# Moving weight and input splits to later steps, and reordering the last step, in a gated scan with two MLPs

### What does this kernel compute?

```python
f = lower_bound + (1 - lower_bound) * sigmoid(f_logit)
h[t] = f[t] * h[t-1] + (1 - f[t]) * x[t]            # scan over the tokens
x1 = leaky_relu(h @ w_in1, 0.01) @ w_out1           # first MLP
g  = where(x1 @ w_in2 > 0, x1 @ w_in2, exp(min(x1 @ w_in2, 0)) - 1)
out = g @ w_out2                                    # second MLP (ELU)
```

### Which lines change?

Three edits. (1) In the first pair of the second MLP, the split of the last block's `w_in` goes from step p = 0 to p = 4, that of the last block's `w_out` from p = 1 to p = 6, and the four splits of the next pair's input go from p = 3, 4, 5, 6 to p = 3, 5, 6, 7. (2) In the last step TensorE makes S1*T1 (the product into `c_ps`) before A12*B21, and ScalarE takes its snapshot before `one_minus21`. (3) In the last step block 11 of the ELU is made as relu(h) - relu(1 - exp(h)), with the second term on ScalarE, in place of VectorE's min/add and the following max/add.

```diff
+    X_AT = (3, 5, 6, 7)
@@ scalar
+            def one_minus11(s):
+                sc.wait_ge(exp11, in_mlp(s))
+                nc.scalar.activation(e[:, 0, cols(s)], e[:, 0, cols(s)], ACT.Relu, bias=1.0, scale=-1.0).then_inc(em11_last, 1)
@@ scalar last_step
                 snap1(s)
+                snap5(s)
                 one_minus21(s - 1)
-                snap5(s)
                 snap2(s)
                 split_w(s - 1)
                 split21(s - 1)
                 from_hidden11(s)
+                one_minus11(s)
                 from_hidden_w(s)
@@ extra, on scalar and on vector
-                if r == PAIRS and p == 0:
+                if r == PAIRS and p == 4:
                     split_w_in(2 * H - 1)
-                if r == PAIRS and p in (0, 1):
-                    split_w_out(2 * H - 2 + p)
+                if r == PAIRS and p in (0, 6):
+                    split_w_out(2 * H - 2 + p // 6)
@@ scalar extra (vector the same)
+                elif r == PAIRS:
+                    if p in X_AT:
+                        split_x(r + 1, X_AT.index(p) + 1)
                 elif r + 1 < R and p >= 3 and p < 7:
                     split_x(r + 1, p - 2)
@@ vector
+            def act11_last(s):
+                ve.wait_ge(em11_last, 1)
+                nc.vector.scalar_tensor_tensor(out=e[:, 0, cols(s)], in0=c[:, 0, cols(s)], scalar=0.0, in1=e[:, 0, cols(s)],
+                                               op0=ALU.max, op1=ALU.subtract).then_inc(elu11, 1)
@@ vector last_step
-                expm1_11(s)
-                act11(s)
+                act11_last(s)
@@ tensor last_step
                 product(s, A11, B11, a, True).then_inc(m1_done, 1)
+                pe.wait_ge(c12_ready, s)
+                product(s, S1, T1, c_ps, True).then_inc(m5_done, 1)
                 pe.wait_ge(c11_ready, s)
                 product(s, A12, B21, b_ps, True).then_inc(m2_done, 1)
-                pe.wait_ge(c12_ready, s)
-                product(s, S1, T1, c_ps, True).then_inc(m5_done, 1)
```

More of the change, by code:

```diff
@@ L223, in bass_gated_scan__leaky_mlp__elu_mlp @@
         em11, em_w, em21 = sem("em11"), sem("em_w"), sem("em21")
+        em11_last = sem("em11_last")
         elu11, elu_w, elu21 = sem("elu11"), sem("elu_w"), sem("elu21")
@@ L915, in extra @@
                         t_sums(r + 1, 2 * p - 1)
-                    if 3 <= p < 7:
+                    if r == PAIRS:
+                        if p in X_AT:
+                            split_x(r + 1, X_AT.index(p) + 1)
+                    elif 3 <= p < 7:
                         split_x(r + 1, p - 2)
```

### What does the profiler show before the change?

One profiled execution on the slowest core, in us unless ns is written; L12 is line 12 of the kernel. 1 busy time (PEld: TensorE's weight loads), 2 busy tenths in 40 slices (PEclk: granted clock), 3 DMA queues, 4 the chain that ended last, 5 costly groups with the idle time before them and its releaser, 6 DMA issues.

```text
span 1005.8 us, 12438 instructions
## 1 busy us (share of the span) xinstructions
PE 998.9 (99%) x4374; PEld 821.2 (82%) x4374; DVE 817.5 (81%) x1066; ACT 615.3 (61%) x949; POOL 48.1 (5%) x69
## 2 busy tenths in 40 slices
PE   9999999999999999999999999999999999999998
PEld 5888888888888888888888888888888888888886
DVE  7574888788788788788889888888888888888785
ACT  5765545535545644556676666766676767666664
POOL 0231110000000000022200000000000000000000
PEclk9999999999999999999999999999999999999999
DMA  6403100300300200103130110010011011001001
GB/s 200 154 21 104 59 5 1 124 1 1 125 1 1 95 31 1 61 13 104 43 115 1 33 52 1 1 57 27 1 42 42 1 43 42 0 1 42 1 1 42
DMA packets 24830, 42.41 MB, mean 42 GB/s; under 512 B 2240, under 2 KB 18624, under 8 KB 24768
## 3 DMA queue, kind: packets, MB, share of 16 engines
q1 hardware_dynamic: 24192, 41.36, 12.1%
q10 hardware_dynamic: 576, 0.26, 0.1%
HBM read 29.16 MB, written 12.45 MB: 41 GB/s over the span
## 4 chain that ended last, share of the span: by engine, by line
PE 96%; DVE 3%; DMA 1%; ACT 0%; issue 0%; SPq 0%; DVEq 0%
PE y_ps L1066 17%; PE y_ps L1067 17%; PE y_ps L1068 17%; PE a_ps L1058 8%; PE a_ps L1059 8%; PE a_ps L1057 8%; PE c_ps L1057 4%; PE c_ps L1058 4%; PE c_ps L1059 4%; PE b_ps L1058 2%; PE b_ps L1059 2%; PE b_ps L1057 2%; PE a_ps L1088 1%; PE a_ps L1089 1%; PE a_ps L1090 1%; DMA x_in<-xT 1%
## 5 line engine op out<-in xcount | busy, mean ns | idle before, releaser
L1066 PE MATMUL y_ps<-g_hi,w_out_hi 128*128 128x506 f32 (+1 forms) x760 | 296.4, 390 | 0.3
L1067 PE MATMUL y_ps<-g_lo,w_out_hi 128*128 128x506 f32 (+1 forms) x760 | 296.1, 390 | 0.0
L1068 PE MATMUL y_ps<-g_hi,w_out_lo 128*128 128x506 f32 (+1 forms) x760 | 296.0, 389 | 0.0
L1066 PEld LDWEIGHTS y_ps<-g_hi,w_out_hi 128*128 128x128 f32 x760 | 143.3, 189 | 33.2 <-DVE g_lo L858 2.2
L1068 PEld LDWEIGHTS y_ps<-g_hi,w_out_lo 128*128 128x128 f32 x760 | 143.3, 189 | 29.1
L1067 PEld LDWEIGHTS y_ps<-g_lo,w_out_hi 128*128 128x128 f32 x760 | 143.3, 189 | 28.7
L526 ACT CAST g_hi<-e 128x1012 fp32r<-128x1012 f32 (+1 forms) x87 | 91.0, 1045 | 102.4 <-DVE e L844 101.2
L1058 PE MATMUL a_ps<-x_lo,w_in_hi 128*128 128x506 f32 (+1 forms) x352 | 137.2, 390 | 0.0
L1059 PE MATMUL a_ps<-x_hi,w_in_lo 128*128 128x506 f32 (+1 forms) x352 | 137.1, 390 | 0.0
L1057 PE MATMUL a_ps<-x_hi,w_in_hi 128*128 128x506 f32 (+1 forms) x352 | 136.9, 389 | 0.0
L858 DVE TENSOR_TENSOR g_lo<-e,g_hi 128x1012 fp32r<-128x1012 f32 (+1 forms) x87 | 105.4, 1212 | 6.8 <-ACT g_hi L526 1.8
(11 more groups left out here) (108 smaller groups left out, 1477.4 us busy)
## 6 DMA issues: line engine op xcount, KB each, us to landing
w_in_raw<-w_in SPq DMA_DIRECT2D x32, 128.0 KB, 2.7
mid<-result SPq DMA_DIRECT2D x8, 506.0 KB, 3.3
x_in<-mid SPq DMA_DIRECT2D x4, 1012.0 KB, 5.8
outT<-result SPq DMA_DIRECT2D x8, 506.0 KB, 3.5
f_in<-f_logitT SPq DMA_DIRECT2D x6, 506.0 KB, 4.8
x_in<-xT SPq DMA_DIRECT2D x6, 506.0 KB, 5.8
result<-w_out SPq DMA_DIRECT2D x8, 256.0 KB, 5.0
w_out_raw<-w_out SPq DMA_DIRECT2D x8, 256.0 KB, 2.9
```

Of the source, the lines that this page charges most:

```text
L1066: nc.tensor.matmul(out, w_out_hi[:, p, at], hi, start=(p == 0 and j == 0), stop=False)
L1067: nc.tensor.matmul(out, w_out_hi[:, p, at], lo, start=False, stop=False)
L1068: last = nc.tensor.matmul(out, w_out_lo[:, p, at], hi, start=False, stop=(p == H - 1 and j == 1))
```

### What were the times without the change?

| what | value |
|---|---|
| median of 3 runs | 1008.49 us |
| the profiled execution | 1008.66 us, span 1005.8 us, granted clock 1.0 |
| PE busy | 998.9 us (99%), 4374 matmuls |
| DVE busy | 817.5 us (81%) |
| ACT busy | 615.3 us (61%) |
| chain that ended last | PE 96%, DVE 3%, DMA 1% |
| start of matmul after matmul in the steady part | 0.23 us |
| PEld idle before `down12`'s first weights in step 40 (517.68 us) | 0.56 us, released by DVE g_lo L858 |
| DVE min/add of block 11, L810, in the last step (991.76 us) | 0.42 us |
| PEld idle before `down12` of the step before, in the last step (991.29 us) | 0.34 us, released by DVE g_lo L858 |

### What did the forecast say?

The prediction took TensorE, 99% busy, to bound the kernel, so that only its waits could be won. From 1008.49 us it took 0.8 for steps 40 and 41 and 0.45 for the last step: about 1007.2 us, range 1006.2 to 1008.4.

### Faster or slower?

| | before | after |
|---|---|---|
| median of 18 runs | 1008.63 us (1007.62 to 1009.78) | 1007.04 us (1005.6 to 1008.03) |
| profiled execution | 1008.66 us, span 1005.8 us | 1006.76 us, span 1004.7 us |
| PE busy / matmuls | 998.9 us / 4374 | 997.2 us / 4374 |
| DVE busy | 817.5 us | 817.7 us |
| ACT busy | 615.3 us | 616.3 us |

The account below looks back on a forecast made before the run.

Parts of the forecast that it names:

- TensorE bounds the kernel, and only its waits can be won: Whole kernel: TensorE is 99% busy and no matmul is removed; the waits near the change are small.
- Steps 40 and 41 are each 0.4 to 0.5 us too long: Steps 40 and 41: 0.49 and 0.40 us too much behind VectorE's weight splits; moving these wins 0.8 us.
- The new places have room: Moved splits: each stands where an input split of up to 1.2 us stood, or beside a narrow one, in 10.20 us steps.
- The exchanged products win little: Last step: the 0.42 us wait goes, but TensorE arrives sooner at the next, set by the unmoved second snapshot; little won.
- Block 11's min/add off VectorE: Last step: VectorE's 0.42 us leaves the way to the wide split, the 0.52 us wait before down12 goes; step wins 0.45.
- The other side: Three steps lose 0.5 us each, the exchange delays block 11's sum, nothing won: about 1009.2 us; no chance of its own.

### Why was the prediction right?

The predicted time was 1007.2 us (1006.2 to 1008.4); measured were 1007.04 us against 1008.63 before, ratio 0.9983 (0.9977 to 0.9989). The main cause: in the first two steps of the second MLP (steps 40 and 41; a step is one block of d_ff for one pair of token tiles) VectorE worked through weight splits first and delivered the split activations too late to TensorE, which stood idle for 0.56 and 0.55 us. With the splits of the weights and inputs moved, and nothing else, these two steps went from 10.66 and 10.60 us to 10.20 each, 0.86 us, and the kernel took 1007.51 us against 1008.98 of the kernel before in that series.

Point by point:

- *TensorE bounds the kernel, and only its waits can be won.* Right: the matmuls are the same 4374, and the trace accounts for 1.24 us by distances between matmuls.
- *Steps 40 and 41 are each 0.4 to 0.5 us too long, and moving 1.08 us and 0.6 us of VectorE's work covers it; 0.8 us in all.* Measured 0.86. That each weight split caused its own step's loss was shown: with `w_in`'s moved and `w_out`'s left, step 40 fell to 10.20 and step 41 stayed at 10.63; with `w_out`'s moved and `w_in`'s left it was 10.65 and 10.20. The prediction did not name what made a split of 0.6 us enough to cost 0.40: step 41 also held 1.39 us of sums for the next inputs. That ScalarE's share of the splits was not the late part, its rounding in these steps shows: it stood idle for 0.61 and 0.56 us until VectorE had finished the activations.
- *The new places have room, for input splits of up to 1.2 us stood there in steps of 10.20.* Right, and only because the input splits moved too. With them left in place the step with the `w_in` split took 10.74 us and the one with the `w_out` split 10.35. Idle work added to free steps put the edge near 1.65 us: 1.4 us of it cost nothing, 1.7 us cost 0.05, 2.25 us cost 0.59, 2.85 us 1.1.
- *The exchanged products win little, since TensorE then waits for the second snapshot.* Right. (A snapshot is ScalarE's copy of a product out of PSUM, which the next product in that buffer waits for.) Alone the exchange took the last step from 16.37 to 16.34 us, and the wait of 0.42 us turned up one product later. The second snapshot waits for the product before it, which has the same place in either order: it began 2.95 us after the step's first matmul before and 2.94 with the exchange.
- *Block 11's min/add off VectorE takes 0.36 us of waiting away; 0.45 us for the whole step.* Alone it was worth 0.34 us, with the exchange 0.38 in one trace and 0.35 in another (16.37 to 16.02), so the exchange adds nothing that can be told from the spread of 0.06 us. The wait of 0.52 us had held the matmuls up by 0.36 us, and that came off: what was left of it in the changed kernel's trace, 0.19 us of idle weight load, held them up by 0.04. The term was 0.07 us or more too large, because the prediction added 0.09 us to the 0.36 without a wait that would give it, and none did.
- *The other side, moved splits that fill VectorE at p = 4, 6 and 7.* It did not happen, but it is a real mechanism: with the weight splits moved and the input splits left in place it cost 0.54 us at p = 4 and 0.15 at p = 6.

The sum, 1.25 us, agrees with the 1.24 us that the trace accounts for. That the medians differ by 1.59 us is no evidence of more: the interval goes from 1.1 to 2.3 us. The two executions of which the trace was taken both ran at 10.20 us a step in steps 24 to 39; how many of the others ran at 10.30 is not known, and it can move a total by 1.6 us. So it is in part luck that the median of 1007.04 lies so close to 1007.2: that of the kernel before alone went from 1008.63 to 1008.98 from one series to the next. The forecast is borne out by the distances and not by that agreement. In the chances, 0.84 was given to a change within 0.2%, where 0.17% lies.

The Trainium skill, in Perfetto Trace Analysis, section Identifying Performance Opportunities, says to find the gaps between the slices of the engine that is to be sped up and to determine what blocks it there. This case's trace agrees: the idle weight loads of 0.56 and 0.55 us, both released by VectorE, led to the 0.86 us. Its section Optimizing Scalar/DVE Operations says that work may be given to ScalarE where VectorE is saturated. Here that paid although VectorE was not saturated: it was 81% busy, ScalarE, 61% busy, took over block 11's term, and 0.34 us went.

### What carries over to other kernels?

Side work on a helper engine has an edge in each step, and the busy share does not give it: here VectorE could take about 1.65 us of side work per step of 10.2 or 10.3 us (1.4 us cost nothing, 1.7 us 0.05), and above that TensorE lost about one for one. What a step already holds counts: a split of 0.6 us cost 0.40 us in the step that also held 1.39 us of sums. Measure the edge with idle work in steps that have none, then lay the side work out one piece per step, and move the piece that already stood there too.

A wait that is filled or removed is won only if the next wait isn't set by the same source. Three matmuls, half of `down11`, put into a wait of 0.41 us, in front of the product that waits for the second snapshot, cost 0.45 us in one order of the work behind them and won 0.20 us in another; look at what releases the next two waits before moving work into the first.

### What did the runs show of the hardware?

The same steps took 10.20 us in some executions and 10.30 in others, in code that no kernel here changed. These are first matmuls into `b_ps` of steps 34 and 35 (508 columns), before and in the run with the moved splits alone:

```profile
442.46 0.39 PE L1057 MATMUL b_ps<-x_hi,w_in_hi 128*128 128x508 f32 x1
...
452.66 0.39 PE L1057 MATMUL b_ps<-x_hi,w_in_hi 128*128 128x508 f32 x1
```

```profile
442.60 0.39 PE L1064 MATMUL b_ps<-x_hi,w_in_hi 128*128 128x508 f32 x1
...
452.90 0.39 PE L1064 MATMUL b_ps<-x_hi,w_in_hi 128*128 128x508 f32 x1
```

The distances are 10.20 and 10.30 us: the 45 matmuls of a step follow each other every 0.227 us or every 0.229. The granted clock was 1.00 in this stretch in both. Of 14 traces, 10.20 us stands in four (before, the change twice, the half of `down11` alone), 10.30 in nine, and one (block 11 alone) went from 10.20 to 10.30 between the two pairs. Over the 16 steps of the two pairs this is at most some 1.6 us, more than the 1.24 us of the change. The instructions up to there do not decide it alone: the changed kernel and the three with a reordered last step are equal up to the last step, and of their five traces three have 10.20 and two 10.30; the three with a reordered last step ran on one chip and show 10.20 once and 10.30 twice. What does decide it is open. The same 508 columns took 10.30 us in the second MLP's last steps in every trace.

A second place that varies is in step 25, 350 us from the start, at a weight load for which the profile names no releaser. It was 0.43 us before, 0.57 after, and from 0.34 to 1.16 us in the 14 traces, the most in the run with the input splits left in place, all in code common to all kernels. One pair later, in step 33, the same instruction waited for 0.31 to 0.61 us in the same way.

```profile
351.37 0.19 PEld L1066 LDWEIGHTS y_ps<-g_hi,w_out_hi 128*128 128x128 f32 x1 [1.16 <-issue]
```

The traces show what it waited for. It is the first load of `down11` of a new pair, which waits until ScalarE has copied the sums of the pair before out of `y_ps`, and in all 14 traces, in step 25 as in step 33, it starts 0.06 to 0.08 us after the last of ScalarE's three copies has ended. In step 25 these copies stand behind an activation of the next pair's input, which waits for a transfer. In the run with 1.16 us:

```profile
347.87 1.05 ACT L431 ACTIVATE f_in<-f_in 128x1016 f32<-128x1016 f32 x1 [2.66 <-DMA f_in<-f_logitT]
...
349.76 1.53 ACT L569 COPY result<-y_ps 128x506 f32<-128x506 f32 x3
```

Where ScalarE had stood idle before that activation for 1.93 us the load waited for 0.43, for 2.08 us 0.57, for 2.66 us 1.16, and up to 1.72 us always 0.34: above that it is the landing of the input that moves the time, not VectorE. No run here moved the copies or the transfer. Both places are why single times in this study (1006.17 to 1009.82 us) decide nothing, and why the readings rest on distances between matmuls inside the steps concerned.
